# Two of GpSimd's four early feature pairs of W_out sums go behind the gathers of the second row block

### What is the reference?

```python
def _moe2_ref(x, w_in, w_out):          # x 1536x512, w_in 512x2048, w_out 2048x512
    h = x @ w_in
    g = np.where(h > 0.0, h, 1.0 * (np.exp(np.minimum(h, 0.0)) - 1.0))
    return (g @ w_out).astype(np.float32)
```

### What does the change do?

Of the eight feature pairs, GpSimd forms the sums of the first two, and not of the first four, before it gathers the second block's rows. The sums of the third and fourth pairs come behind these gathers, ahead of those of the other four. Instructions, data and the waits of each are the same.

```diff
             for t in range(1, TB):
                 gather_tile(t)
-            for p in range(FP // 2):
+            for p in range(FP // 4):
                 sum_terms(p)
             pool.wait_ge(y_stored, (end + FREE) * 16)
             pool.wait_ge(idle_done, end)
@@
                 if i:
                     pool.wait_ge(x2_turned, i)
                 gather_tile(TB + i)
-            for p in range(FP // 2, FP):
+            for p in range(FP // 4, FP):
                 sum_terms(p)
```

### What did one profiled run look like?

How to read it: one execution, slowest core, us unless ns; L and a number is a source line. 1 busy time by engine, 2 the same in 40 slices (tenths; PEclk the granted TensorE clock), 3 DMA queues, 4 the chain that set the end, 5 groups by cost and what they waited for, 6 DMA issues and landing times.

```text
span 512.0 us, 9939 instructions
## 1 busy us (share of the span) xinstructions
PE 498.3 (97%) x3540; PEld 427.3 (83%) x3541; DVE 353.1 (69%) x832; ACT 308.3 (60%) x647; POOL 88.2 (17%) x139
## 2 busy tenths in 40 slices
PE   8999999999999999999899999999999999999995
PEld 3777777757999999999698888898988898989995
DVE  5788878858651555557777888688666568666665
ACT  4788777711341444465676777676666676666563
POOL 7000000002121111228712222005100000300001
PEclk9999999999999999999999999999999999999999
DMA  8399788831696499997920000002200000200002
GB/s 217 102 327 330 252 284 283 299 125 37 203 345 238 165 352 356 382 341 264 349 58 0 1 1 1 2 0 104 63 0 2 2 0 1 82 1 2 0 1 82
DMA packets 41270, 72.36 MB, mean 141 GB/s; under 512 B 4036, under 2 KB 11460, under 8 KB 41220
## 3 DMA queue, kind: packets, MB, share of 16 engines
q1 hardware_dynamic: 36402, 61.61, 34.9%
q0 software_dynamic: 2320, 7.60, 4.8%
q10 hardware_dynamic: 2498, 2.51, 1.4%
HBM read 57.56 MB, written 14.16 MB: 140 GB/s over the span
## 4 chain that ended last, share of the span: by engine, by line
PE 82%; DVE 6%; ACT 4%; DMA 4%; issue 3%; POOL 1%; SPq 0%; DVEq 0%; POOLq 0%; ACTq 0%
PE ps_sum L2145 20%; PE ps_h L2053 11%; PE ps_g L2126 8%; PE ps_y L1791 8%; PE ps_g L2133 7%; PE ps_g L2127 7%; PE ps_qk L1812 4%; PE ps_pv L1874 4%; PE ps_turn L1842 4%; PE ps_pv L1855 2%; PE ps_pv L1888 1%; DVE acts L1653 1%; DMA k_pair<-in_k 1%; DMA in_raw<-in_moe_w_in 1%; DVE acts L1638 1%
## 5 line engine op out<-in xcount | busy, mean ns | idle before, releaser
L1163 ACT ACTIVATE a_hi<-acts 128x512 fp32r<-128x512 f32 (+1 forms) x72 | 50.2, 703 | 46.4 <-DVE acts L1644 22.1
L2126 PE MATMUL ps_g<-x_hi,in_hi 128*128 128x512 f32 x184 | 72.9, 396 | 0.8 <-ACT acts L1144 0.2
L2127 PE MATMUL ps_g<-x_hi,in_lo 128*128 128x512 f32 x184 | 72.2, 392 | 0.0
L1657 DVE TENSOR_TENSOR a_lo<-acts,a_hi 128x512 fp32r<-128x512 f32 (+1 forms) x72 | 57.6, 801 | 17.2 <-ACT a_hi L1163 16.7
L1638 DVE SCALAR_TENSOR_TENSOR acts<-below_zero,acts 128x512 f32<-128x512 f32 x48 | 34.0, 709 | 48.1 <-ACT below_zero L1148 47.9
L2053 PEld LDWEIGHTS ps_h<-xg_t,up_w 128*128 128x128 f32 x576 | 65.6, 192 | 0.9 <-ACT xg_t L1079 0.2
L2053 PE MATMUL ps_h<-xg_t,up_w 128*128 128x128 f32 x576 | 65.9, 275 | 0.0
L997 ACT ACTIVATE prob<-prob,low 128x288 f32<-128x288 f32 (+1 forms) x96 | 48.2, 504 | 19.8 <-DVE low L1295 19.8
L2145 PE MATMUL ps_sum<-t_hi,a_hi 128*128 128x256 f32 x192 | 54.6, 284 | 0.8 <-DVE a_lo L1657 0.8
L2145 PE MATMUL ps_sum<-t_lo,a_hi 128*128 128x256 f32 x192 | 54.3, 283 | 0.0
L2145 PE MATMUL ps_sum<-t_hi,a_lo 128*128 128x256 f32 x192 | 54.2, 282 | 0.0
(11 more groups left out here) (234 smaller groups left out, 1097.0 us busy)
## 6 DMA issues: line engine op xcount, KB each, us to landing
raw<-in_moe_w SPq DMA_DIRECT2D x16, 1024.0 KB, 7.1
up_w<-in_moe_w SPq DMA_DIRECT2D x16, 1024.0 KB, 10.0
in_raw<-in_moe_w_in SPq DMA_DIRECT2D x4, 1024.0 KB, 11.6
out_t<-in_moe_w_out SPq DMA_DIRECT2D x4, 1024.0 KB, 9.5
rows<-zeros SPq DMA_DIRECT2D x2, 1792.0 KB, 11.8
v_pair<-in_v SPq DMA_DIRECT2D x8, 384.0 KB, 5.8
rows<-x_tok SPq DMA_DIRECT2D x6, 512.0 KB, 7.1
k_pair<-in_k SPq DMA_DIRECT2D x7, 432.0 KB, 4.5
```

The costliest lines, as they stand in the source:

```text
L1163: act.activation(a_hi[:, TO[part], :], acts[:, FROM[part], :], ACT.Copy).then_inc(a_hi_done[part], 1)
L1657: dve.tensor_tensor(a_lo[:, TO[part], :], acts[:, FROM[part], :], a_hi[:, TO[part], :], ALU.subtract).then_inc(a_lo_done[part], 1)
L2126: pe.matmul(to, high[:, c, :], x_hi[:, c, :], start=(c == 0), stop=False)
L2127: pe.matmul(to, low[:, c, :], x_hi[:, c, :], start=False, stop=False)
```

### How long did it take before?

| | before |
|---|---|
| median of 3 runs | 513.96 us (513.12 to 514.09) |
| profiled execution | 513.86 us, span 512.0 us |
| TensorE (PE) busy | 498.3 us, 97% |
| VectorE (DVE) busy | 353.1 us, 69% |
| ScalarE (ACT) busy | 308.3 us, 60% |
| GpSimd (POOL) busy | 88.2 us, 17% |
| granted TensorE clock | 0.998 |

### What was predicted before the run?

The prediction took TensorE to wait for VectorE at the dense stage's start. Its terms, -1.6 us regained and +0.5 us paid, summed to -1.1 us, giving 512.9 us, between 512.0 and 514.4.

### What happened to the run time?

The edit hardly moved the run time (+0.34%).

The changed kernel takes 515.52 us (514.79 to 516.24, nine runs) against 513.74 us for the kernel before beside it: a ratio of 1.0034, with a 95% interval from 1.0024 to 1.0044. It is slower by 1.8 us. The profiled execution has a span of 513.4 us against 512.0.

What follows compares the result with a forecast made beforehand.

Steps and rivals of the forecast that it cites:

- The gain at the start: Start of the dense stage: VectorE's first activation comes about 1.8 us earlier, and TensorE gets back at most 1.6 us.
- No term too late, no gather sooner: Second block: gathers still wait for the store at about 251.75 us; moved sums end about 265.5, before ScalarE's 269.06.
- The price on VectorE, put at 2.5 us for two pairs: Steps 1 and 2: moved sums stretch VectorE's additions by 1.3 us a pair, about 2.5 us for two.
- Most of it is absorbed: Steps 1 and 2: of VectorE's 2.5 us delay, only 0.5 us was put on TensorE's path.
- The other side: Step 1 has less room than step 3 had; all 2.5 us reach TensorE, giving 514.9 or 515.1 us; slower given 0.11.

### Why was the prediction wrong?

The main cause of the measured loss is GpSimd's work at its new place. The eight moved subtractions run from 258.3 to 266.8 us beside VectorE's operations of steps 0 and 1 and stretch them, until TensorE waits 1.7 us for the low halves of step 1's activations. With those subtractions left out and all else as in the change, the kernel took 512.1 us against 513.8 before; with the change it took 515.5. With eight subtractions of that size, whose result nobody reads, added to the kernel before at the same place, it took 518.1 us; in its trace 1.2 us of the loss arose in the first 17 us of the span and 3.9 us in the dense stage.

Point by point:

- *The gain at the start.* The prediction had VectorE freed from GpSimd at 242 us and TensorE given back its 1.6 us of waiting. That held: GpSimd's early sums ended at 240.8 us, and TensorE's next large group of matmuls began at 254.88 us instead of 256.80, 1.9 us sooner, of which 0.2 us were there before the stage began. The kernel without the moved sums kept 1.7 us to the end (512.1 against 513.8).
- *No term too late, no gather sooner.* Both held. The moved sums ended at 266.8 us, ScalarE took the third pair's terms at 269.87, and GpSimd came out of its wait for the store at 252.0 us against 251.75.
- *The price on VectorE, put at 2.5 us for two pairs.* This term was mis-sized. It came from the fifth pair's sums, where only three additions were stretched, by 1.3 us: VectorE stood still for the first 0.6 us of those sums, and the activation that followed kept its 0.69 us. In step 1 VectorE works without a break. There t_lo took 1.69 us instead of 0.69, in_lo 1.76 instead of 1.23, the activation 1.22 instead of 0.69, the three additions 2.60 instead of 1.34, and the two a_lo 2.62 instead of 0.68 + 0.96: together 4.3 us more than without the moved sums. One pair alone cost 2.5 us there.
- *"Most of it is absorbed", 0.5 us on TensorE's path.* This is the step that failed. TensorE's path paid 2.7 us, and 3.1 where the clock fell: the stage went from 1.85 us ahead of the kernel before in step 1 to 0.83 and 1.29 us behind it at its end in the two traces of the change. In step 1 the product that waited began at 266.27 us, as late as before (266.30), so the whole lead was gone. VectorE and ScalarE were besides 0.8 us later than before at step 2. In the trace without a fall of the clock TensorE paid this delay at step 3: it waited 0.8 us for ScalarE there, where it had waited 0.2. That TensorE ran almost without waiting beside the fifth pair's sums showed that VectorE and ScalarE had some room at step 3, not that each pair finds such room. With one pair moved and not two, TensorE waited only 0.7 us in and just behind step 1, but then 0.8 at step 3, and the kernel took 514.2 us: both steps seem to be paid from the same room.
- *The other side.* The prediction named the outcome, VectorE's whole delay reaching TensorE, with 514.9 to 515.1 us; 515.5 was measured. The direction was right, and that the number is so near is partly luck: VectorE's delay was 4.3 us and not 2.5, but it did not all reach TensorE. About 1.6 us was taken up, most of it in short gaps in which VectorE had stood still before, and 2.7 us came through.

What stays open: the two traces of the change end the dense stage 1.3 and 0.8 us later than before, while the medians differ by 1.8 and 1.9 us. The clock fell behind the long wait in one of the two and cost 0.5 us at the end. It does not explain the rest: the execution with that fall has a mean granted clock of 0.996, the one without it 0.998, and of the nineteen executions of the change the twelve with 0.998 or more have a median of 515.4 us. Both traced executions are below the median of their kind (515.18 and 514.68 us, against 515.5 and 515.7); where the slower ones lose the remainder was not traced.

### What carries over to other kernels?

Moving one engine's work out of a crowded stretch gives back what it cost there, and costs anew where it lands; both sides must be priced from VectorE's operations that it will meet, one by one, not from what the same work cost in a stretch where VectorE had little to collide with. That the bottleneck engine showed no wait beside one burst of such work does not prove that the next burst is free, since both may be paid from the same room. A total of waits that stays the same (1.6 and 1.9 us here) can hide that one wait was traded for another.

### What did the hardware show that was not expected?

In the stretches read here, GpSimd stretched VectorE's operations only where both inputs lie in SBUF, the on-chip memory that holds the tiles. Three subtractions with one input in PSUM, where TensorE's products land (x_lo from ps_x), can be compared: they run beside GpSimd's early sums in the kernel before, and beside an idle GpSimd (from 240.8 us on) after the change. VectorE's timeline of the kernel before:

```profile
240.91 1.89 DVE L1601 TENSOR_TENSOR x_lo<-ps_x,x_hi 128x512 fp32r<-128x512 f32 x3 [1.34 <-ACT x_hi L1106]
245.02 3.26 DVE L615 TENSOR_TENSOR in_lo<-in_raw,in_hi 128x1024 fp32r<-128x1024 f32 x2
```

and of the changed kernel:

```profile
240.70 1.89 DVE L1601 TENSOR_TENSOR x_lo<-ps_x,x_hi 128x512 fp32r<-128x512 f32 x3 [2.37 <-ACT x_hi L1106]
244.80 2.35 DVE L615 TENSOR_TENSOR in_lo<-in_raw,in_hi 128x1024 fp32r<-128x1024 f32 x2
```

The x_lo take 1.89 us in both, the two in_lo, both of whose inputs are in SBUF, 3.26 and 2.35. The Trainium skill's GPSIMD Engine Reference, section Specifications, says that GpSimd shares its SBUF interfaces with VectorE and that they contend where VectorE's instruction has two SBUF inputs; the traces agree, and add the size: an addition of 128x256 went from 0.42 to 0.85 us, a t_lo of 128x512 from 0.69 to 1.69. Which engine loses differs: the activation beside the fifth pair's sums in the kernel before, with both inputs in SBUF, kept its 0.69 us, and there it was GpSimd's subtraction at 272.30 us that took 1.09 us, against 0.74 for the one before it.

TensorE's granted clock fell to half for about 3 us soon after a wait of 1.7 us in one trace of the change, and soon after one of 1.8 us in the trace with the eight added subtractions. It stayed full behind the wait of 1.7 us in the other trace of the change, and never left 1.00 between 250 and 280 us in the kernel before, whose longest wait there was 1.4 us.
